# Second dense layer from three products of rounded halves, low halves streamed, and paired row maxima in a top-32 attention kernel

**Trace summary.** One profiled execution on the slowest core, in us unless ns is written; L12 is line 12 of the kernel. 1 busy time (PEld: TensorE's weight loads), 2 busy tenths in 40 slices (PEclk: granted clock), 3 DMA queues, 4 the chain that ended last, 5 costly groups with the idle time before them and its releaser, 6 DMA issues.

```text
span 1264.7 us, 23792 instructions
## 1 busy us (share of the span) xinstructions
PE 1179.8 (93%) x8132; PEld 1049.2 (83%) x8132; DVE 909.6 (72%) x1997; ACT 746.7 (59%) x1579; POOL 678.8 (54%) x714
## 2 busy tenths in 40 slices
PE   4666899999999999999999999999979999998998
PEld 3555789999799899889999979999767888887886
DVE  7999999999899998998999989500661553334500
ACT  5877777776788777778776667622014343433342
POOL 3766766544556545455554444422115776676833
PEclk9877899999999999999999999999969999998999
DMA  5221212311331320231131131051335135554100
GB/s 135 79 79 50 74 24 58 104 33 25 79 91 29 99 62 26 55 92 43 48 100 32 25 90 53 5 192 59 118 111 184 66 129 180 177 178 162 39 10 12
DMA packets 151284, 101.44 MB, mean 80 GB/s; under 512 B 81597, under 2 KB 130749, under 8 KB 151168
## 3 DMA queue, kind: packets, MB, share of 16 engines
q1 hardware_dynamic: 143664, 83.71, 22.8%
q0 software_dynamic: 4000, 11.28, 2.5%
q10 hardware_dynamic: 3504, 4.93, 1.1%
HBM read 90.46 MB, written 11.27 MB: 80 GB/s over the span
## 4 chain that ended last, share of the span: by engine, by line
PE 84%; DVE 12%; issue 1%; ACT 1%; POOL 0%; DMA 0%; POOLq 0%; SPq 0%; DVEq 0%; ACTq 0%
PE mB L1295 23%; PE mB L1308 15%; PE sB L1519 7%; PE mB L1519 7%; PE oB L1372 6%; PE sB L1347 6%; PE tB L1407 5%; DVE top L850 5%; DVE work L862 4%; PE mB L1524 3%; PE sB L1524 3%; PE tB L1559 2%; PE oB L1392 1%; PE mB L1318 1%; PE tB L1249 1%
## 5 line engine op out<-in xcount | busy, mean ns | idle before, releaser
L850 DVE MAX8 top<-work 128x8 f32<-128x576 f32 x432 | 304.2, 746 | 0.0
L662 POOL TENSOR_TENSOR score<-score,under 128x576 f32<-128x576 f32 x144 | 185.3, 1287 | 155.1 <-ACT under L1124 152.7
L1295 PE MATMUL mB<-x_hi,w_hi 128*128 128x256 f32 (+1 forms) x768 | 235.9, 307 | 4.7 <-POOL x_lo L703 2.4
L1295 PE MATMUL mB<-x_lo,w_hi 128*128 128x256 f32 (+1 forms) x768 | 228.4, 297 | 0.0
L1295 PE MATMUL mB<-x_hi,w_lo 128*128 128x256 f32 (+1 forms) x768 | 228.3, 297 | 0.0
L862 DVE MATCH_REPLACE8 work<-top,work 128x576 f32<-128x576 f32 x288 | 211.8, 743 | 0.0
L1308 PE MATMUL mB<-hT,wo 128*128 128x256 f32 (+1 forms) x768 | 195.2, 406 | 0.0
L1308 PEld LDWEIGHTS mB<-hT,wo 128*128 128x128 f32 x768 | 142.0, 190 | 35.1
L895 DVE CAST e_hi<-e_raw 128x4096 fp32r<-128x4096 f32 x16 | 48.1, 3004 | 161.3 <-SPq L635 115.8
L1295 PEld LDWEIGHTS mB<-x_hi,w_hi 128*128 128x128 f32 x768 | 146.9, 191 | 5.2 <-issue 2.6
L1295 PEld LDWEIGHTS mB<-x_lo,w_hi 128*128 128x128 f32 x768 | 147.1, 192 | 0.0
(11 more groups left out here) (179 smaller groups left out, 2415.7 us busy)
## 6 DMA issues: line engine op xcount, KB each, us to landing
e_raw<-in_moe_w_dram SPq DMA_DIRECT2D x16, 2048.0 KB, 12.2
wo<-in_moe_w_out_dram SPq DMA_DIRECT2D x32, 768.0 KB, 4.8
vsb<-in_v_dram SPq DMA_DIRECT2D x64, 128.0 KB, 2.5
qraw<-in_q_dram SPq DMA_DIRECT2D x63, 64.0 KB, 2.1
kraw<-in_k_dram SPq DMA_DIRECT2D x31, 128.0 KB, 2.5
rows_dram<-yrow ACTq DMA_DIRECT2D x15, 256.0 KB, 2.0
hT<-in_moe_w_a_dram SPq DMA_DIRECT2D x12, 256.0 KB, 3.1
hT<-in_moe_w_b_dram SPq DMA_DIRECT2D x12, 256.0 KB, 2.9
```

Source lines behind the costliest of these rows:

```text
L662: pool.tensor_tensor(score[:, m % RING, 0:S], score[:, m % RING, 0:S], under[:, :], ALU.subtract).then_inc(masked, 1)
L850: ins = dve.max(best8, src)
L1295: ins = pe.matmul(bank[:, 0:size], ww[:, w, kk, at], x[:, kk, 0:size], start=n == 0, stop=n == 3 * KD - 1)
```

**Old kernel.**

| | before |
|---|---|
| time, median of 3 (lowest to highest) | 1265.59 us (1263.29 to 1266.29) |
| the profiled execution's own time | 1266.61 us |
| span of the profiled execution | 1264.7 us |
| TensorE matmul (PE) busy | 1179.8 us, 93% |
| VectorE (DVE) busy | 909.6 us, 72% |
| ScalarE (ACT) busy | 746.7 us, 59% |
| GpSimd (POOL) busy | 678.8 us, 54% |
| chain that ended last | PE 84%, DVE 12% |
| first layer, second layer in that chain | 23%, 15% |

**Computes.**

```python
scores = scale * np.matmul(q, k.transpose(0, 1, 3, 2))          # 4 x 8 x 576 x 576
kth = np.partition(scores, -32, axis=-1)[..., -32:-31]
scores = np.where(scores >= kth, scores, -1e9)
attn = np.exp(scores - scores.max(-1, keepdims=True)); attn = attn / attn.sum(-1, keepdims=True)
x = np.matmul(attn, v)                                          # regrouped to 2304 x 512
y = (x @ w_a) * (x @ w_b) @ w_out                               # 512 -> 1536 -> 512
e = np.argmax(y @ w_gate, axis=1)                               # one of 8 experts for each token
out = gate_w * (np.maximum(y @ w1[e], 0) @ w2[e])               # 512 -> 1024 -> 512
```

**Patch.** The second layer is computed as three products: high weights with high hidden values, high weights with the low remainder, low weights with high. ScalarE rounds the product of a and b, and GpSimd subtracts to get the remainder. At the start all weights are split piece by piece; the low halves of the first layer's weights and both halves of the output weights are stored to scratch memory. The first layer's low halves come back from there, one unit at a time in a ring of six buffers, and the output weights come back as two halves in two buffers. VectorE computes the negated maximum and the scaled threshold for two tiles at once. The order of buffers in on-chip memory is changed too.

```diff
-        items += [(("y", c, d, f, f + 1), 0.00169 * sizes[c]) for d in range(n_d) for f in range(n_ff)]
+        items += [(("y", c, d, f, f + 1), 0.036 + 0.00127 * sizes[c]) for d in range(n_d) for f in range(n_ff)]
...
-    PIECE = FF // 3
-    PIECES = 2 * KD * 3
+    PIECE = DM
+    STEPS = FF // PIECE
+    BLOCKS = PIECE // P
+    W_PIECES = 2 * KD * STEPS
+    PIECES = W_PIECES + KF
     FIRST_SPLIT = 1
+    PIECE_SLOT = []
+    for w in range(W_PIECES):
+        PIECE_SLOT.append(FIRST_SPLIT + w)
+        if w % 2 and len(PIECE_SLOT) - w - 1 < KF:
+            PIECE_SLOT.append(FIRST_SPLIT + w)
+    CHUNKS = 2 * B
+    HALVES = 2 * KF
...
+        low_dram = nc.dram_tensor("low_dram", (HALVES, P, DM), F32).ap()
+        out_hi_dram = nc.dram_tensor("out_hi_dram", (KD, P, FF), F32).ap()
+        out_lo_dram = nc.dram_tensor("out_lo_dram", (KD, P, FF), F32).ap()
...
-        w_lo = sb1("w_lo", [P, 2, KD, FF], F32R)
-        wo = sb1("wo", [P, 2, KF, P])
+        h_hi = sb1("h_hi", [P, KF, WIDEST], F32R)
+        LOWS = 6
+        w_lo = sb1("w_lo", [P, LOWS, DM], F32R)
...
+        h_lo = sb1("h_lo", [P, KF, WIDEST], F32R)
+        wo_hi = sb1("wo_hi", [P, 2, FF], F32R)
+        wo_lo = sb1("wo_lo", [P, 2, FF], F32R)
+        B_RING = 3
+        STAGES = 6
...
+        def piece_of(n):
+
+            order = []
+            for w in range(W_PIECES):
+                order.append(("w", w // KD % 2, w % KD, w // (2 * KD)))
+                if w % 2 and len(order) - w - 1 < KF:
+                    order.append(("out", len(order) - w - 1))
+            return order[n]
+
+        def piece_high(n):
...
+        def y_end(chunk, d):
+
+            batch, c = chunk // 2, chunk % 2
+            plan = PLAN_FIRST if chunk == 0 else PLAN
+            s = next(s for s in range(SLOTS) if any(u[:3] == ("y", c, d) and u[4] == KF for u in plan[s]))
+            return (batch + 1) * SLOTS + s
+
+        OUT_LOADS = {}
+        for i in range(CHUNKS * KD):
+            at = y_end((i - 2) // KD, (i - 2) % KD) + 1 if i >= 2 else A_FIRST + 1 + i
+            OUT_LOADS.setdefault((at // SLOTS, at % SLOTS), []).append(i)
...
+            def store_piece(n):
+
+                what, at = piece_of(n), slice(n % STAGES * PIECE, (n % STAGES + 1) * PIECE)
+                sp.wait_ge(w_low, n + 1)
+                low = stage_lo[:, at].bitcast(F32).rearrange("p (j n) -> p j n", n=P)
+                if what[0] == "w":
+                    _, w, kk, c = what
+                    units = slice(2 * c * BLOCKS + w, 2 * (c + 1) * BLOCKS, 2)
+                    sp.dma_start(low_dram[units, :, kk * P:(kk + 1) * P].rearrange("j p n -> p j n"), low
+                                 ).then_inc(split_out[n % STAGES], 16)
+                else:
+                    cols = slice(what[1] * P, (what[1] + 1) * P)
+                    high = stage_hi[:, at].bitcast(F32).rearrange("p (j n) -> p j n", n=P)
+                    sp.dma_start(out_lo_dram[:, :, cols].rearrange("j p n -> p j n"), low).then_inc(split_out[n % STAGES], 16)
+                    sp.dma_start(out_hi_dram[:, :, cols].rearrange("j p n -> p j n"), high).then_inc(split_out[n % STAGES], 16)
+
+            def load_low(n):
+
+                sp.dma_start(w_lo[:, n % LOWS, :].bitcast(F32), low_dram[n % HALVES]).then_inc(low_in[n % LOWS], 16)
+
+            def load_wo(i):
+                if i >= 2:
+                    made(sp, ("y", (i - 2) // KD % 2, (i - 2) % KD), (i - 2) // (2 * KD) + 1)
+                for half, src in ((wo_hi, out_hi_dram), (wo_lo, out_lo_dram)):
+                    sp.dma_start(half[:, i % 2, :].bitcast(F32), src[i % KD]).then_inc(wo_in[i % 2], 16)
...
+                    for n in pieces_at(g, s - 1):
+                        store_piece(n)
+                        if n + STAGES < PIECES:
+                            load_piece(n + STAGES)
+                    if g == 0 and s == A_FIRST // 2:
+                        all_stored(sp, PIECE_SLOT.index(s))
+                        for n in range(LOWS):
+                            load_low(n)
+                    if g == 0 and s == A_FIRST:
+                        all_stored(sp, PIECES)
+                    for unit, of in dense_units(g, s):
+                        if unit[0] in "ab" and unit_no(unit, of) + LOWS < CHUNKS * HALVES:
+                            made(sp, unit, of)
+                            load_low(unit_no(unit, of) + LOWS)
...
+            def lower_h(c, f, batch):
+
+                hidden_ready(pool, h_high, c, f, batch)
+                pool.tensor_tensor(h_lo[:, f, 0:SIZES[c]], a_sb[:, f % B_RING, 0:SIZES[c]],
+                                   h_hi[:, f, 0:SIZES[c]].bitcast(F32), ALU.subtract).then_inc(h_low, 1)
+
             def hidden(units):
 
                 for unit, g in units:
-                    if unit[0] == "b":
-                        _, c, f = unit
+                    kind, c, f = unit[:3]
+                    if kind == "b":
                         copied(pool, unit, g)
-                        pool.tensor_tensor(hT[:, f, 0:SIZES[c]], hT[:, f, 0:SIZES[c]], b_sb[:, f % B_RING, 0:SIZES[c]],
-                                           ALU.mult).then_inc(mlp_hidden, 1)
+                        pool.tensor_tensor(a_sb[:, f % B_RING, 0:SIZES[c]], a_sb[:, f % B_RING, 0:SIZES[c]],
+                                           b_sb[:, f % B_RING, 0:SIZES[c]], ALU.mult).then_inc(mlp_hidden, 1)
+                        if f > 0:
+                            lower_h(c, f - 1, of_batch(unit, g))
+                    if kind == "y" and unit[2:4] == (0, 0):
+                        lower_h(c, KF - 1, of_batch(unit, g))
...
+                    for n in pieces_at(g, s):
+                        at = slice(n % STAGES * PIECE, (n % STAGES + 1) * PIECE)
+                        pool.wait_ge(w_high, n + 1)
+                        if n >= STAGES:
+                            pool.wait_ge(split_out[n % STAGES], stored(n - STAGES))
+                        pool.tensor_tensor(stage_lo[:, at], stage_w[:, at], piece_high(n).bitcast(F32), ALU.subtract
+                                           ).then_inc(w_low, 1)
+                    if (g, s) == (0, A_FIRST):
+                        all_stored(pool, PIECES)
                     what = turning(g, s)
...
-                    if i == 0:
-                        dve.tensor_scalar(negm[:, r:r + 1], top[:, u, 0:1], -SCALE, None, ALU.mult
-                                          ).then_inc(top_ready, 1)
-                    if 8 * (i + 1) == TOP_K:
-                        dve.tensor_scalar(edge[:, r:r + 1], top[:, u, TOP_K - 1:TOP_K], STEEP, None, ALU.mult
-                                          ).then_inc(edge_ready, 1)
-                    else:
+                    if 8 * (i + 1) < TOP_K:
                         dve.match_replace(work[:, u, :], best8, src, GONE).then_inc(steps, 1)
 
...
+                            r = s % RING
+                            if i == 0:
+
+                                dve.tensor_scalar(negm[:, r:r + 2], top[:, :, 0], -SCALE, None, ALU.mult
+                                                  ).then_inc(top_ready, 1)
+                            if 8 * (i + 1) == TOP_K:
+                                dve.tensor_scalar(edge[:, r:r + 2], top[:, :, TOP_K - 1], STEEP, None, ALU.mult
+                                                  ).then_inc(edge_ready, 1)
                         if i == 1:
...
+            def round_h(c, f, batch):
+
+                hidden_ready(act, mlp_hidden, c, f, batch)
+                act.copy(h_hi[:, f, 0:SIZES[c]], a_sb[:, f % B_RING, 0:SIZES[c]]).then_inc(h_high, 1)
+
             def dense(unit, g):
 
                 kind, c, u = unit[:3]
                 size, chunk = SIZES[c], of_batch(unit, g)
                 if kind == "a":
                     made(act, unit, g)
-                    act.copy(hT[:, u, 0:size], mB[:, bank_of(unit), 0:size]).then_inc(mlp_act, 1)
+                    if u >= B_RING:
+                        hidden_ready(act, h_low, c, u - B_RING, chunk)
+                    elif c == 1 or chunk > 0:
+                        hidden_ready(act, h_low, 1 - c, KF - B_RING + u, chunk - 1 + c)
+                    act.copy(a_sb[:, u % B_RING, 0:size], mB[:, bank_of(unit), 0:size]).then_inc(mlp_act, 1)
                 elif kind == "b":
                     made(act, unit, g)
-                    if u >= B_RING:
-                        hidden_ready(act, c, u - B_RING, chunk)
-                    elif c == 1 or chunk > 0:
-                        hidden_ready(act, 1 - c, KF - B_RING + u, chunk - 1 + c)
                     act.copy(b_sb[:, u % B_RING, 0:size], mB[:, bank_of(unit), 0:size]).then_inc(mlp_act, 1)
+                    if u > 0:
+                        round_h(c, u - 1, chunk)
                 elif kind == "y":
+                    if unit[2:4] == (0, 0):
+                        round_h(c, KF - 1, chunk)
...
-                        act.wait_ge(edge_ready, n + 1)
```

(97 more changed lines are left out.)

12 lines of the change are left out of this document (4 added, 8 removed).

**Predicted.** TensorE was taken as the limit from slot 25 of the first batch, VectorE before dense work. Savings of 33 + 4 less 15 us of waits gave 22 us, so 1243 us, range 1225 to 1258 us.

**Outcome.** The edit cost 1.7% of the run time.

| | before | after |
|---|---|---|
| time, median (lowest to highest) | 1265.94 us (1263.29 to 1268.09) | 1286.26 us (1284.01 to 1292.02) |
| the profiled execution's own time | 1266.61 us | 1287.87 us |
| span | 1264.7 us | 1286.1 us |
| busy: PE, DVE, ACT, POOL | 1179.8, 909.6, 746.7, 678.8 us | 1162.0, 927.3, 781.1, 773.1 us |
| moved by the transfer engines | 101.44 MB | 192.78 MB |

The ratio after to before is 1.0173, 95% interval 1.0141 to 1.0205: the change costs 20 us.

A forecast was written before the change was run, and what follows sets the result against it.

The forecast's parts named there:

- The size of the products' gain: Second layer on TensorE: three products replace each float32 product, 192 of each width, taking 33 us off TensorE.
- nearly all of it on the path: Second layer: nearly all of the 33 us taken off TensorE was claimed to shorten the kernel's time.
- one operation for a pair saves VectorE 0.14 us a tile: Attention's maximum and threshold on VectorE: 20 us less busy over 144 tiles, 4 us on the path.
- The tail: After the attention: doubled output-weight loads must land within a 5.3 us output block; 6 us of waits taken.
- The other engines: VectorE, GpSimd's 96 more subtractions or ScalarE's 96 more copies hold TensorE for 4 us.
- The way to the other side that was named: Doubled loads and streamed low halves share transfer engines; 16 waits of 3 us plus GpSimd delays, 1274 us; slower 0.07.

**Why the prediction was wrong.**

It forecast 1243 us, 22 us less than before; the kernel took 1286.3 us, 20 us more.

**The main cause, the largest of several, is the one-line change of the cost of a second-layer step in the placing of units.** The changed kernel with three other losses taken out (one-column maxima and thresholds again, the first expert loaded later, the output weights copied whole instead of split) took 1262.7 us with the new placing and 1245.0 us with the old, 17.6 us apart. It was tested on that kernel, not on the changed one alone; but in both, 103 tiles of the steady attention took 585 to 587 us, against 562 us with the old placing and 583 us before the change. The 562 us come from an execution 7.6 us faster than the median of its kernel, which varied between 1237 and 1249 us, so the medians are the better measure. The prediction did not price this line at all. The new cost is closer to what a step takes (0.44 against 0.54 us at 320 columns), yet it moved first-layer units and the logits' work into slots that already had much: a slot with one unit and logits got a second unit and went from 7.9 to 10.3 us. TensorE stood 1.60 us before that unit until ScalarE had copied a bank, and behind that wait its granted clock fell to 0.50, the 1.2 GHz level, for some 3 to 4 us in two of three batches, which made the slot 11.1 us instead of 9.6 there. Slots that got lighter did not give as much back, so 36 slots grew from 196 to 206 us. Why just these slots are dear (the transposes of queries, the product with v or ScalarE's order) was only read from the trace, and no run took them apart.

**The size of the products' gain was right.** The prediction took 33 us off TensorE. With the three products put alone into the kernel before, it took 1233.0 against 1266.7 us, 34 us less, 22 of them in the steady attention.

**The step "nearly all of it on the path" failed.** It held for the products alone, in the old order of work. In the changed kernel TensorE's busy time from 240 to 774 us fell from 530.6 to 515.7 us while the tiles came no faster: the saving came back as waits, most of them for ScalarE, because the order of the work had been changed with it.

**The step "one operation for a pair saves VectorE 0.14 us a tile" had the wrong sign.** Alone a two-column operation took 0.15 to 0.17 us, so the saving would have been real; but from 20 to 140 us a two-column maximum took 376 ns and a threshold 631 ns on the mean, against 140 and 144 ns for one column, as 14 of 21 of them ended only with an operation of GpSimd. With one-column operations alone put back, the kernel took 1279.4 us, 7 us less. A row of the profile before told it: the same kind of operation took 575 ns on two columns and 154 ns on one. The Trainium skill, "VectorE: DVE Perf Modes", section "What auto-detection actually checks", says that an operation with a single source takes a mode with two ports if source and destination are in SBUF and their outermost non-unit dimensions are both even or equal; and the Trainium skill, "SBUF — State Buffer", section "SBUF: two separate sides", that the second port pair is locked by either VectorE or GpSimd for a whole instruction. The trace agrees for these shapes: one column 144 ns, two columns 0.80 us in one case beside GpSimd's subtraction of 1.26 us, both ending together.

**The tail was mis-sized, and by another cause.** 6 us were taken for waits for the output weights in the tail. After 774 us TensorE waited 2.3 us for them, and 8.2 us in the whole run. But the load of the first expert, 4 MB, now stood ahead of streamed low halves in the queue, so that one landed after 13.6 us instead of the usual 2.8 and TensorE waited 3.7 us; and VectorE's split of that expert (2.3 and 5.0 us) ran beside GpSimd's last two operations and stretched them from 0.9 us to 2.6 and 5.0 us, with the second layer waiting 3.8 us. Behind each of the two waits the granted clock stood at about 0.50 for 3 to 5 us and products started 0.267 instead of 0.147 us apart, by an estimate from these figures another 4 us; the prediction had no clock in its sum. With that load issued later, nothing else changed, the kernel took 1273.0 us, 13 us less, and neither wait nor fall of the clock was left. The Trainium skill, "SBUF — State Buffer", section "SBUF: two separate sides", puts under the same lock an operation of VectorE with two inputs in SBUF against one of GpSimd that reads SBUF. By its durations the trace agrees: GpSimd's 2.57 us and its 5.03 us each end 0.7 us after the operation of VectorE beside them, nearly the 0.88 us that they take alone.

**The other engines were priced too low.** 4 us were taken for 96 more roundings and subtractions. With these left out of the kernel with the three losses taken out, it was 6.7 us faster. And 12 more pieces of weights to split made the tiles up to 9 us late in the first 100 us. With the output weights copied whole later on instead of split, the 16th tile was on time, but the copies then made tiles 3 to 5 us late, and the kernel took 1284.6 us, 2 us less; how much of the split's cost reaches the end is not shown.

**The way to the other side that was named was not the one.** It had output blocks waiting 3 us each, 16 times; there were six such waits in the whole run, three of them of 1.4 to 2.9 us inside the attention, and leaving the stream of low halves out gained nothing (1266.6 against 1262.7 us).

The sum, each step a measured difference of medians: 1266.7 us before; the products alone, -33.6; everything else that makes and loads the halves, +12.0 (1245.0); the new placing, +17.6 (1262.7); paired operations, the expert's load and the split of the output weights together, +23.6 (1286.3). The last three alone give 6.8, 13.3 and 1.7 us, which leaves 2 us to how they act together. These sums join runs on several chips, whose kernels before lay at 1265.1 to 1266.7 us, and both the 12.0 and the 17.6 us hang on the kernel with the old placing, whose times varied most, 1237 to 1249 us: by the ratios to the kernels before, the placing is worth 15 us, and 10 to 21 us by the ends of their intervals.

**What to carry to other kernels.**

Price every line of a change that moves work between slots, even one that adds no instruction: a list of costs that places units in order is part of the schedule, and a truer cost can give a worse order. Time the fast core of a change alone first (here three products, 34 us), then add what it needs part by part; what vanishes between two steps is named by that. Before widening a small VectorE operation from one column to two, look for a row with that shape in the profile: it may wait for GpSimd. Where small loads are streamed, look what large load stands ahead of them in the same queue, and what the engine that waits for it does when it lands. And price a new wait of TensorE above its length: look in the windows behind it for the granted clock.

**What the runs showed of the hardware.**

A two-column float32 operation on VectorE (128x2) took 0.15 to 0.17 us with GpSimd idle or between its operations, and up to 1.27 us beside one, ending within 0.04 us behind it; a one-column one took 138 to 144 ns on the mean. GpSimd's 128x320 subtraction took 0.88 us by itself and 5.03 us beside a 4.98 us subtraction of VectorE, ending 0.7 us after that. After waits of TensorE of 3.7 and 3.8 us, and after most but not all of 1.6 us, the granted clock stood at 0.50 (1.2 GHz) for 3 to 5 us, and products of 320 columns started 0.267 us apart instead of 0.147. A 256 KB load behind a 4 MB one landed after 13.6 us instead of 2.8 us. And in the steady attention 103 tiles took 562.0 us with 156 GB/s moved and 561.6 us with 60, in the executions profiled: the traffic cost nothing measurable there.
